# Two wide routed slots listed from the first ten blocks and run in the place of the wait for the final list

### Which function is being tuned?

```python
# attention: B, H, S, D = 4, 8, 768, 40; a scan over t with state C, n, m
C = f * C + i * outer(v_t, k_t); n = f * n + i * k_t
y_t = sigmoid(o_t) * (C @ q_t) / max(|n . q_t|, 1)
x = y.transpose(0, 2, 1, 3).reshape(3072, 320)
# dense layer: d_ff = 2048
h = x @ w_in
g = np.where(h >= 1, h, np.where(h <= -1, 0.0, (h + 1) ** 2 / 4))
x2 = g @ w_out
# routed layer: 8 experts, F = 1024
logits = x2 @ w_gate
expert = argmax(logits); gate = softmax(logits)[expert]
for e in range(8):
    out[expert == e] = gate * (np.maximum(x2[expert == e] @ w1[e], 0) @ w2[e])
```

### What was edited?

`EARLY = 2` wide slots are filled from the tokens of blocks 0 to 9 alone. In block 11, VectorE counts the full pairs of 128 that each expert has by then (`early_experts`, `early_rows`), TensorE turns the small list, GpSimd fetches four rows of the slot table (`table_rows`) and gathers both slots' tokens; SyncE loads their weights and ScalarE and VectorE split those of slot 0. Behind block 11 TensorE runs slots 0 and 1 in pieces, among them the rank of the last block, the transposes of the final list and those of slot 2. VectorE makes the final list, now of the 17 other slots with what slots 0 and 1 took left out (`shift`), with the splits of slots 0 and 1 between its steps. The number of slots and their kinds stay. The buffers of the routed layer are placed anew, over tiles that block 11 no longer uses. `turn_y`, `first_wide`, `w1_high` and the other helpers of the routed layer move ahead of the blocks' bodies unchanged but for what is shown.

```diff
--- before.py
+++ after.py
+EARLY = 2
+EARLY_BLOCKS = NBLK - 2
+assert KINDS.startswith("P" * EARLY) and (EARLY_BLOCKS * 2 * P - E * (2 * P - 1)) / (2 * P) > EARLY - 1
...
+            if slot < EARLY:
+                c[row, C_PAIR], c[row, C_ROW], c[row, C_C1] = slot, 2 * slot + i, BIG
+                continue
...
+                    if not att:
+                        sp.wait_ge(sm["e_listed"], 1)
+                        load_routed(0)
+                        load_routed2(0)
+                        refill(0)
...
             def last_stores(t):
                 store_x2(t)
+                refill2(0)
             all_blocks(sp, body, first_loads, last_stores)
...
-            sp.wait_ge(sm["e_listed"], 1)
-            load_routed(0)
-            load_routed2(0)
-            refill(0)
+            sp.wait_ge(sm["e_listed"], 2)
             load_routed(2)
             load_routed2(2)
             refill(1)
-            refill2(0)
...
+            def table_rows(t, turn):
+                rows = EARLY * 2 if turn == 1 else HALVES
+                for tt in range(2):
+                    pool.wait_ge(slots_st[tt], 16 * (t - 1) if turn == 1 else 16 * NBLK)
+                pool.wait_ge(sm["row_ready"], turn)
+                pool.sem_inc(sm["pool_passed"], 1)
+                pool.indirect_dma_start(tab[0:rows, :], None, slots_dram.rearrange("(r s) c -> r (s c)", s=P),
+                                        bass.IndirectOffsetOnAxis(ap=rowi[0:rows, 0:1], axis=0)).then_inc(sm["tab_in"], 16)
+            def gather(s):
+                if s >= 4:
+                    pool.wait_ge(sm["y_ready"], s - 3)
+                rows = EARLY_BLOCKS * 2 * P if s < EARLY else N + 1
+                for half in range(WIDTH[s]):
+                    q = HALF0[s] + half
+                    pool.sem_inc(sm["pool_passed"], 1)
+                    pool.indirect_dma_start(xg[s % 4][half][:, :], None, x2_dram[0:rows, :],
+                                            bass.IndirectOffsetOnAxis(ap=idx_tok[:, q:q + 1], axis=0)).then_inc(xg_in[s % 4][half], 16)
...
+                    if not att and p == 5:
+                        for tt in range(2):
+                            pool.wait_ge(x2_st[tt], 16 * t)
+                        pool.wait_ge(sm["zrow"], 16)
+                        pool.wait_ge(sm["list_done"], 1)
+                        gather(0)
                     gated(t, p)
+                    if not att and p == 1:
+                        table_rows(t, 1)
+                    if not att and p == 6:
+                        gather(1)
...
-            pool.wait_ge(sm["row_ready"], 1)
-            pool.indirect_dma_start(tab[0:HALVES, :], None, slots_dram.rearrange("(r s) c -> r (s c)", s=P),
...
+            table_rows(NBLK, 2)
             for tt in range(2):
...
-            pool.wait_ge(sm["list_done"], 1)
-            for s in range(4):
+            pool.wait_ge(sm["list_done"], 2)
+            for s in range(EARLY, 4):
                 gather(s)
...
+                    if not att and p in (4, 5):
+                        w1_high(0, p - 4)
...
             def tail(t):
+                w2_high(0, 0)
+                w2_high(0, 1)
                 g_high(t, NP1 - 1)
+                y_high(0)
                 x2_copy(t, 0)
                 x2_copy(t, 1)
                 route_exp(t)
...
-            w1_high(0, 0)
-            w1_high(0, 1)
-            y_high(0)
             h_high(0, 0)
+            w1_high(1, 0)
             h_high(0, 1)
-            w1_high(1, 0)
+            w1_high(1, 1)
             h_high(0, 2)
-            w1_high(1, 1)
             h_high(0, 3)
-            w2_high(0, 0)
-            w2_high(0, 1)
+            y_high(1)
+            h_high(1, 0)
+            w2_high(1, 0)
+            h_high(1, 1)
+            w2_high(1, 1)
+            h_high(1, 2)
+            h_high(1, 3)
             act.wait_ge(sm["list_done"], 1)
-            for s in range(NS):
+            out_gate(0)
+            w1_high(2, 0)
+            w1_high(2, 1)
+            y_high(2)
+            w1_high(3, 0)
+            w1_high(3, 1)
+            w2_high(2, 0)
+            w2_high(2, 1)
+            act.wait_ge(sm["list_done"], 2)
+            for s in range(EARLY, NS):
...
+            def early_experts(t):
+                dve.wait_ge(sm["base_ready"], t)
+                then(dve.memset(zer[:, :], 0.0))
+                then(dve.memset(capped[:, 0:1], 0.0))
+                then(dve.scalar_tensor_tensor(cntE[:, :], base[:, :], 1.0, cst[:, C_AREA:C_AREA + E], ALU.add, ALU.subtract))
+                then(dve.tensor_tensor(cmp[:, :, 0:EARLY_BLOCKS], cntE[:, :].unsqueeze(2).to_broadcast([P, E, EARLY_BLOCKS]),
+                                       cst[:, C_K128 + 2:C_K128 + 2 * EARLY_BLOCKS + 2:2].unsqueeze(1).to_broadcast([P, E, EARLY_BLOCKS]), ALU.is_gt))
+                then(dve.tensor_reduce(npair[:, :], cmp[:, :, 0:EARLY_BLOCKS], AX.X, ALU.add))
+                then(dve.tensor_tensor_scan(cum[:, 0:E], npair[:, :], zer[:, 0:E], 0.0, ALU.add, ALU.add))
+                then(dve.tensor_scalar(ind[:, 0:E], cum[:, 0:E], cst[:, C_PAIR:C_PAIR + 1], None, ALU.is_le))
+                then(dve.tensor_reduce(ep[:, :], ind[:, 0:E], AX.X, ALU.add))
+                dve.tensor_copy(eb[:, :], ep[:, 0:1].to_broadcast([P, P])).then_inc(sm["eb_ready"], 1)
+            def early_rows():
+                then(dve.tensor_scalar(drow[:, 0:E], npair[:, :], -2.0, float(AREA), ALU.mult, ALU.add))
+                then(dve.tensor_tensor(indr[:, 0:E], ind[:, 0:E], drow[:, 0:E], ALU.mult))
+                then(dve.tensor_reduce(row[:, :], indr[:, 0:E], AX.X, ALU.add))
+                then(dve.tensor_tensor(row[:, :], row[:, :], cst[:, C_ROW:C_ROW + 1], ALU.add))
+                dve.tensor_copy(rowi[:, :], row[:, :]).then_inc(sm["row_ready"], 1)
+                then(dve.tensor_scalar(capped[:, 1:E + 1], cum[:, 0:E], float(EARLY), None, ALU.min))
+                then(dve.tensor_tensor(taken[:, :], capped[:, 1:E + 1], capped[:, 0:E], ALU.subtract))
+                then(dve.memset(shift[:, :], 0.0))
+                then(dve.tensor_scalar(shift[:, 0:E], taken[:, :], 2.0, None, ALU.mult))
+            def early_loads():
+                dve.wait_ge(sm["tab_T"], 1)
+                then(dve.tensor_copy(e_int[:, 0:EARLY], bank_dc[:, 0:2 * EARLY:2]))
+                dve.tensor_tensor(e_new[:, 1:EARLY], e_int[:, 1:EARLY], e_int[:, 0:EARLY - 1], ALU.not_equal).then_inc(sm["e_listed"], 1)
+            def early_tokens():
+                dve.wait_ge(sm["tab_T"], 2)
+                then(dve.tensor_copy(idx_tok[:, 0:2 * EARLY], bank_dc[:, 128:128 + 2 * EARLY]))
+                dve.tensor_copy(gate_slot[:, 0:2 * EARLY], bank_dc[:, 256:256 + 2 * EARLY]).then_inc(sm["list_done"], 1)
...
+                    if not att and p == 0:
+                        early_experts(t)
...
+                    if not att:
+                        if p == 0:
+                            early_rows()
+                        elif p == 1:
+                            early_loads()
+                        elif p == 5:
+                            early_tokens()
+                        if p in (5, 6):
+                            w1_low(0, p - 5)
             def tail(t):
+                w2_low(0, 0)
+                w2_low(0, 1)
                 g_low(t, NP1 - 1)
+                y_low(0)
                 route_expert(t)
+                h_low(0, 0)
                 route_gate(t, True)
                 route_slot(t)
...
-            then(dve.tensor_scalar(part[:, 0:E], npair[:, :], 2.0, None, ALU.mult))
+            h_low(0, 1)
+            then(dve.tensor_scalar(shift[:, E:2 * E], npair[:, :], 2.0, None, ALU.mult))
...
+            w1_low(1, 0)
...
+            h_low(0, 2)
...
+            y_low(1)
...
+            w1_low(1, 1)
+            h_low(1, 0)
+            dve.wait_ge(sm["tab_T"], 3)
...
+            dve.tensor_tensor(e_new[:, EARLY:NS], e_int[:, EARLY:NS], e_int[:, EARLY - 1:NS - 1], ALU.not_equal).then_inc(sm["e_listed"], 1)
+            h_low(1, 1)
+            w2_low(1, 0)
+            h_low(1, 2)
+            w2_low(1, 1)
+            h_low(1, 3)
+            dve.wait_ge(sm["tab_T"], 4)
+            then(dve.tensor_copy(idx_tok[:, 2 * EARLY:HALVES], bank_r[:, 2 * EARLY:HALVES]))
+            dve.tensor_copy(gate_slot[:, 2 * EARLY:HALVES], bank_r[:, 128 + 2 * EARLY:128 + HALVES]).then_inc(sm["list_done"], 1)
+            w1_low(2, 0)
+            w1_low(2, 1)
+            y_low(2)
+            w1_low(3, 0)
+            w1_low(3, 1)
+            w2_low(2, 0)
+            w2_low(2, 1)
+            for s in range(EARLY, NS):
...
+            def bank_free(s, n):
+                back = FILL0[s] + n - 2
+                if back < 0:
+                    pe.wait_ge(sm["r_done"], NBLK * NP1 + back + 3)
+                    pe.wait_ge(sm["u_done"], NBLK * NP1 + back + 3)
+                    return
...
+            def second2(s, tiles=range(NT2)):
```

(212 more changed lines are left out.)

118 lines of the change are left out of this document (18 added, 100 removed).

### What does the profiler show before the change?

The page is one execution under the profiler, slowest core; times in us unless marked ns, Lnnn a source line. Parts: engine busy times, 40 slices in busy tenths (PEclk is TensorE's granted clock), DMA queues, the critical chain, the costliest instruction groups (busy, mean ns, idle before and its releaser), DMA issues.

```text
span 839.5 us, 17158 instructions
## 1 busy us (share of the span) xinstructions
PE 764.7 (91%) x5762; PEld 743.2 (89%) x5762; DVE 590.1 (70%) x986; ACT 423.9 (50%) x649; POOL 313.3 (37%) x296
## 2 busy tenths in 40 slices
PE   2888999999999999999999999616999999999994
PEld 1888999999999999999999999506998999999994
DVE  4555768788888888787878784536676777776750
ACT  3024445454554546464545455315666676676751
POOL 3342534544545344444443434332222333231111
PEclk9999999999999999999999999957999999999998
DMA  7942222333232223222222200058753344627200
GB/s 214 310 142 74 76 89 82 96 90 103 86 98 76 88 73 88 73 88 89 73 89 73 89 1 17 16 177 242 235 177 102 111 116 170 205 80 234 83 20 5
DMA packets 40274, 91.28 MB, mean 109 GB/s; under 512 B 6782, under 2 KB 24322, under 8 KB 38827
## 3 DMA queue, kind: packets, MB, share of 16 engines
q1 hardware_dynamic: 36346, 81.69, 31.4%
q0 software_dynamic: 3888, 9.08, 3.8%
HBM read 105.63 MB, written 9.33 MB: 137 GB/s over the span
## 4 chain that ended last, share of the span: by engine, by line
PE 84%; DVE 6%; DMA 3%; issue 3%; ACT 2%; SPq 0%; POOLq 0%; POOL 0%; DVEq 0%; ACTq 0%
PE bank L1238 22%; PE bank L1250 21%; PE bank L1426 13%; PE bank L1374 8%; PE bank L1193 5%; PE bank L1388 3%; PE bank L1184 3%; PE bank L1201 2%; DVE w_l L1039 2%; PE bank L1210 2%; ACT w_h L715 1%; PE bank L1266 1%; PE bank L1264 1%; PE bank L1265 1%; DMA tab<-slot_table,rowi 1%
## 5 line engine op out<-in xcount | busy, mean ns | idle before, releaser
L508 POOL TENSOR_TENSOR g_t<-u_t,r_t 128x512 f32<-128x512 f32 x96 | 135.9, 1416 | 259.0 <-ACT u_t L642 259.0
L637 ACT ACTIVATE r_t<-bank,neg 128x512 f32<-128x512 f32 x96 | 66.0, 688 | 188.1 <-PE bank L1238 188.1
L1250 PE MATMUL bank<-wo_h,g_h 128*128 128x328 f32 x384 | 127.3, 331 | 1.2 <-DVE g_l L927 1.2
L921 DVE TENSOR_SCALAR u_t<-bank 128x512 f32<-128x512 f32 x96 | 66.2, 689 | 82.2 <-ACT r_t L637 51.6
L1250 PE MATMUL bank<-wo_h,g_l 128*128 128x328 f32 x384 | 120.2, 313 | 0.0
L1250 PE MATMUL bank<-wo_l,g_h 128*128 128x328 f32 x384 | 120.1, 313 | 0.0
L574 POOL DMA_INDIRECT out_x<-ob,idx_tok x31 | 37.5, 1209 | 183.8 <-ACT ob L751 170.3
L642 ACT ACTIVATE u_t<-u_t,half 128x512 f32<-128x512 f32 x96 | 69.5, 724 | 39.5 <-DVE u_t L921 38.3
L857 DVE TENSOR_TENSOR_SCAN W<-W,cst 128x512 f32<-128x512 f32 x48 | 83.5, 1743 | 3.7 <-DMA W<-decays 3.7
L1238 PE MATMUL bank<-xT_h,wi_h 128*128 (+1 forms) x384 | 78.6, 287 | 1.6 <-issue 1.6
L1426 PE MATMUL bank<-w_h,h_h 128*128 128x320 f32 x248 | 78.1, 315 | 1.1 <-DVE h_l L1059 1.1
(11 more groups left out here) (211 smaller groups left out, 1934.5 us busy)
## 6 DMA issues: line engine op xcount, KB each, us to landing
raw<-in_w SPq DMA_DIRECT2D x12, 1280.0 KB
W<-decays SPq DMA_DIRECT2D x24, 512.0 KB, 5.1
raw<-in_w SPq DMA_DIRECT2D x12, 1024.0 KB
raw2n<-in_w SPq DMA_DIRECT2D x7, 1280.0 KB
raw1n<-in_w SPq DMA_DIRECT2D x7, 1024.0 KB
raw<-in_w SPq DMA_DIRECT2D x24, 256.0 KB
qG<-in_q SPq DMA_DIRECT2D x24, 180.0 KB
qT<-in_qt SPq DMA_DIRECT2D x48, 80.0 KB
```

The costliest lines, as they stand in the source:

```text
L508: pool.tensor_tensor(g_t[p % 2][:, :], u_t[p % 2][:, :], r_t[p % 2][:, :], ALU.add).then_inc(sm["g_done"], 1)
L637: act.activation(r_t[p % 2][:, :], bank_h[p % 2][:, :], ACT.Relu, bias=neg1[:, 0:1]).then_inc(sm["r_done"], 1)
L921: dve.tensor_scalar(u_t[p % 2][:, :], bank_h[p % 2][:, :], 1.0, -1.0, ALU.min, ALU.max).then_inc(sm["u_done"], 1)
L1250: mm = pe.matmul(bank_acc[tt][:, 0:DL], l[p % 4][:, c], r[:, f, :], start=f == 0 and a == 0, stop=f == NT1 - 1 and a == 2)
```

### What were the times without the change?

| | before |
|---|---|
| median of 3 runs | 843.59 us (843.55 to 843.83) |
| the profiled execution | 841.28 us, span 839.5 us |
| TensorE busy | 764.7 us (91%) |
| VectorE busy | 590.1 us (70%) |
| ScalarE busy | 423.9 us (50%) |
| GpSimd busy | 313.3 us (37%) |
| chain that ended last | TensorE 84%, VectorE 6%, DMA 3%, issue 3%, ScalarE 2% |

### What was predicted before the run?

The bound was taken to be a bridge between two TensorE stages, not an engine's throughput. Filling it gives 32 us, less 2 for the last dense block and 1 for later weights: net 29, so 814.5 us, range 807 to 823.

### What happened to the run time?

Run time went down by 0.96%.

The change takes the kernel from 843.59 us (842.17 to 844.59, 5 runs) to 835.99 us (833.21 to 837.68, 5 runs): ratio 0.9904, 95% interval [0.9879, 0.9929]. It is faster, by 7.6 us where 29 were forecast, and outside the forecast range of 807 to 823 us.

What follows compares the result with a forecast made beforehand.

Steps and rivals of the forecast that it cites:

- Filling the bridge: Between the last dense matmuls and the routed slots: slots 0 and 1 fill TensorE's 33.8 idle us with 31 us of work.
- 1 us for slot 2 and 3 weights arriving later relative to TensorE: At the slots behind the early ones: weights landing later relative to TensorE take 1 us off the 32 us gain.
- The last block: Early list, gathers and splits in the nearly full last dense block, and w2 splits ahead of its last activation: 2 us off.
- The sum: At slot 2: tokens near 574, start near 577 with slots 0 and 1 done, against 609 before: 32 us less.
- The way to the other side: Early list, fetch and gathers hold engines in the last dense block, later slots starve: all 32 us lost, about 846; slower 0.03.

### Why was the prediction wrong?

**Filling the bridge: right.** The prediction said that TensorE, idle for 33.8 of the 90 us from 500 to 590, would run the two early slots there. It now works 79.9 of those 90 us instead of 56.2. The direction was right too: 835.99 us against 843.59, ratio 0.9904 [0.9879, 0.9929].

**Main cause, the weights of the slots behind the early ones.** The prediction took off "1 us for slot 2 and 3 weights arriving later relative to TensorE". That term was mis-sized, and is most of the miss: it measured about 15 us. With the weight loads of slots 3, 4 and 6 left out the changed kernel took 818.4 us, 17.6 us less (16.8 where each time is taken as a ratio to its own runs of the kernel before). With the loads of slots 3 and 4 left out, the only wide slots whose weights it loads anew there, the kernel before lost just 2.3 us. The difference is load time that the change uncovered.

TensorE moved ahead, and the loads moved much less. It is through with slots 0 and 1, the first matmuls of slot 2 and the transposes of slot 3's tokens at 588.5 us, where it was at 613.4 before: 24.9 us earlier. The first pieces of w1 for slots 2, 3 and 4 left SyncE's queue at these times, in the kernel before and in the changed one:

```profile
569.03 0.40 SPq L374 DMA_DIRECT2D raw1n<-in_w  x1
581.63 0.38 SPq L374 DMA_DIRECT2D raw<-in_w  x1
602.03 0.37 SPq L374 DMA_DIRECT2D raw<-in_w  x1
```

```profile
568.72 0.40 SPq L408 DMA_DIRECT2D raw1n<-in_w  x1
573.14 0.39 SPq L408 DMA_DIRECT2D raw<-in_w  x1
593.88 0.37 SPq L408 DMA_DIRECT2D raw<-in_w  x1
```

They left 0.3, 8.5 and 8.2 us earlier. The first cannot leave before the final list, which stands only at 567.95 us (567.77 + 0.18). From 585 to 612 us TensorE now works only 11.85 of the 27 us, where it worked all 27 before. Its waits in the changed kernel:

```profile
593.12 1.56 PE L1474 MATMUL bank<-cst,h_r 128*128 128x128 f32 x8 [4.60 <-ACT h_r L744]
596.25 0.80 PE L1439 MATMUL bank<-yT_h,w_h 128*128 128x256 f32 x2 [1.58 <-DVE yT_t L1052]
611.18 0.77 PE L1439 MATMUL bank<-yT_h,w_h 128*128 128x256 f32 x2 [8.97 <-DVE h_l L1058]
```

None of these matmuls lacks its own weights. The first waits for ScalarE's copy of slot 2's results, the second for VectorE's copy of slot 3's tokens, the last, in the middle of slot 3's first matmuls, for the copies of slot 3's first results. These copies stand, in ScalarE's and VectorE's programs, behind the split of the next slot's w1, and ScalarE stood at these splits until w1 of slot 3 had landed at 587.4 and w1 of slot 4 at 604.3. TensorE comes to slot 4's w1 only at 620.6, or at about 611.6 without the last wait (an estimate, 620.6 - 9.0), and that split was done by 609.2. In the kernel before the programs have the same order, but ScalarE's split of slot 4's w1 ran at 609.5, ahead of slot 3's first matmuls (614.3). This reading is from the traces and the programs. No run put the split behind the copies, so how much of the 15 us that order alone would give back stays open.

The DMA view from 560 to 620 us, the changed kernel first and then without the three slots' loads (busy tenths in 40 slices, and bytes):

```profile
DMA  0000015899999999999999989999981002469999
DMA packets 3463, 14.70 MB, mean 245 GB/s; under 512 B 648, under 2 KB 648, under 8 KB 3024
```

```profile
DMA  0000001289999953359699999850340000479891
DMA packets 2502, 9.93 MB, mean 165 GB/s; under 512 B 595, under 2 KB 596, under 8 KB 2240
```

The stream is solid from about 570 to 604 us (DMA share 1.01, 336 GB/s from 570 to 604), after 8 us in which the DMA engines had almost nothing to do. The Trainium skill (DMA: Bandwidth & Descriptors, Bandwidth) gives 341 GB/s for single transfers of 1 MB, measured for loads that GpSimd issues; this stretch of loads from SyncE, mostly in pieces of 0.25 to 1.3 MB, comes to about the same. Perfetto Trace Analysis in the Trainium skill (Optimization Strategy) speaks of kernels whose most-contended engine changes over time, for which interleaving the regimes may help; here the interleaving took matmuls out of the load-heavy stretch.

**What made the loads late, as far as undoing it shows.**
- Reloads. The prediction did not ask which experts the early slots take. They are two different ones, and the final list begins with the first again: 5.77 MB more (97.05 against 91.28 MB). Swapping the two early slots removed one reload, 2.9 MB. Alone that gave 833.6 us, a gain within the noise (0.8 us by the ratios, give or take 2.5); with the order of loads below already turned round it took the kernel from 832.2 to 826.3 us, which is clear of it.
- Order. w1 of slot 5 was issued ahead of w1 of slot 4. Turned round alone: 832.2 us. In the kernel before the same edit did nothing (842.6 us, ratio 1.0003), since its loads had time.
- One raw buffer. The load of w1 of slot 4 can leave only when w1 of slot 3 has been split. In the changed kernel that split had to wait for slot 3's own load (landed at 587.4). With the early slots swapped slot 3 needs no load, and the split stood behind slot 2's tokens on ScalarE instead. Brought forward, on top of the swap, the order and a last block with its splits and first gather put later, it took the time from 826.0 to 822.9 us.

Making the expert list earlier did not help: with the first load leaving 5.5 us earlier the kernel took 838.2 us. w1 of slot 4 then landed at 608.3 us, later than the 604.3 of the changed kernel, behind two other loads. That edit also put VectorE's splits for slot 1 later, so it does not say what an earlier list by itself is worth.

**The last block: mis-sized, 2 us forecast, 9.9 us found.** The last dense matmul ended at 539.0 us and ends at 548.9 now. GpSimd and VectorE in the changed kernel show it:

```profile
530.56 1.53 POOL L568 DMA_INDIRECT xg<-x_scratch,idx_tok  x1 [5.29 <-DVE gate_slot L1111]
532.40 0.95 POOL L568 DMA_INDIRECT xg<-x_scratch,idx_tok  x1 [0.31 <-issue]
533.37 1.27 POOL L539 TENSOR_TENSOR g_t<-u_t,r_t 128x512 f32<-128x512 f32 x1
...
540.82 1.30 POOL L539 TENSOR_TENSOR g_t<-u_t,r_t 128x512 f32<-128x512 f32 x1 [0.61 <-ACT u_t L689]
541.93 2.93 DVE L1045 TENSOR_TENSOR w_l<-raw,w_h 128x1280 fp32r<-128x1280 f32 x2 [1.36 <-ACT w_h L723]
544.79 0.68 DVE L990 TENSOR_TENSOR g_l<-g_t,g_h 128x512 fp32r<-128x512 f32 x1
```

The last activation runs at 540.82 (534.20 before), behind slot 0's two gathers, which waited for the small list, slot 1's two gathers, and splits of w1. The splits of w2 stand in front of its last split, which starts 8.6 us later than before (544.79 against 536.19). And the last 12 matmuls take 3.35 us where they took 2.09, in a stretch whose granted clock is 0.66 between 545 and 550 us, behind a wait. These engines had idle time in the block, but the added work stands in one chain there, and each piece puts its few us into it. Slot 2 then began at 584.0 us. The sum had it at 577, or 579 with its own 2 us for the last block: 5.0 us later. This part of the miss is read from the trace and not isolated. Putting the first gather and the splits of w2 later in the block brought 3.7 us at its end, but only 0.8 to 2.0 us of the total once the loads were out of the way, which is within the noise.

**The sum again.** At the point named above, with slot 2's first matmuls done, TensorE was 24.9 us ahead of the kernel before, where 32 - 2 = 30 were forecast: 5.1 us short. At the end of the two profiled executions it was 8.2 us ahead (839.5 against 831.3), so 16.7 us were lost behind that point, where 1 was forecast: 15.7 us. That agrees with the 15 us that the runs without the loads show. Together these are 20.8 us of the forecast 29; by the medians the miss is 836.0 - 814.5 = 21.5 us.

**The way to the other side** named two mechanisms: engines held inside the last block, and slots starved behind it. Both happened. GpSimd stood 5.3 us for the small list, but the rest of the hold was short, so not all was given back, and a gain of 7.6 us stayed.

### What carries over to other kernels?

Filling a gap with work from behind it brings the next need forward. Ask of every load behind the gap when it can leave, what stands ahead of it in the issue order, and whether it still lands in time: time saved on the matmuls was paid back on a stream that had been hidden. Ask too what stands behind the first reader of that load in its engine's program: here copies that TensorE needed at 602 us stood behind the split of weights that it needed some 10 us later. A load that is skipped when two neighbours agree is part of a schedule, and a new order of the slots can cost bytes. Several small edits to one stream should be tried together: here the swap and the order gave 2.4 and 3.8 us apart and 9.7 together.

### What was unexpected of the hardware?

Loads of the same size cost 17.6 us (three slots' weights, changed kernel) and 2.3 us (two slots', kernel before): what counted was where the engines stood when they landed. The time of one load of w1, 1.5 MB, went with what had been issued shortly before it: from its last issue the load of slot 4 took 7.21 us in the run with swap, order and lighter last block, where no other weight load had left in the 18 us before it, 9.14 in the changed kernel, 10.72 with the swap alone and 14.61 with the list first. Five runs of the changed kernel spread over 4.5 us; the kernel before spread over 2.4 us in five runs beside them, and over 3.4, 4.8 and 5.6 us in 17, 11 and 17 later ones, so no greater scatter is shown.
